# Moving a causal mix from VectorE to GpSimd, with the rational gate's numerator by Horner's rule from PSUM

### What is the reference?

```python
def attn(x, weight_gen):                       # x (2, 4096, 192), weight_gen (2, 4096, 8 heads, 7 taps)
    w = softmax(weight_gen, axis=-1)
    x_pad = six zero rows in front of each batch's x
    out[b, s, h, :] = sum over k of w[b, s, h, k] * x_pad[b, s + k, h, :]      # heads of 24 channels

def ffn1(x, w_in, w_out):                      # (8192, 192) -> 2048 -> 192
    h = x @ w_in
    return (h * (1.0 / (1.0 + np.exp(-h)))) @ w_out

def ffn2(x, w_in, w_out, a, b):
    h = x @ w_in
    P = a[0] + a[1] * h + a[2] * h**2 + a[3] * h**3
    Q = 1.0 + np.abs(b[0]) * np.abs(h) + np.abs(b[1]) * h**2
    return (P / (Q + 1e-06)) @ w_out

out = ffn2(ffn1(attn(x, weight_gen)))
```

### What was edited?

The mix of block 0 stays on VectorE, before the loop. The mixes of blocks 1 to 15 are the same operations in the same order on GpSimd. From block 2 on they come in six groups, each of which waits for a semaphore of the second network: groups 0, 2 and 4 for the end of a denominator, groups 1, 3 and 5 for the end of a scaled abs, in both cases after which VectorE's numerator is next. The numerator was u = slope * sq, then u = (h * -a1) + u; it is now u = slope * h, then u = (u + -a1) * h, so both operations read h from PSUM and the first waits for abs rather than for the square. At odd steps VectorE's denominator now stands ahead of both numerator operations instead of between them. ScalarE's square no longer waits for the first numerator operation, and in the last block ScalarE makes the slope before the abs.

```diff
--- before.py
+++ after.py
@@ -242,6 +242,54 @@
 
             return 2 * (1 + [lo <= i < hi for lo, hi in WIN_CUTS[0]].index(True))
 
+        XLOADS = 1 + BATCH
+
+        def x_loaded(b):
+
+            return 16 * XLOADS if isinstance(b, int) and b == 0 else b * 16 + 16 * (2 * XLOADS - 1)
+
+        MIX = [("mult", 0), ("mult", 1), ("mult", 2)]
+        for k in range(1, K):
+            MIX.append(("add", k))
+            if k + 2 < K:
+                MIX.append(("mult", k + 2))
+
+        MIX_PACE = [0, 2, 4, 6, 8, 11]
+
+        def mix(eng, b, paced=False):
+
+            rows = xc[:, :].rearrange("p (r d) -> p r d", d=D)
+            eng.wait_ge(s_x, x_loaded(b))
+            base = b * (len(MIX) - 1)
+            for at, (op, k) in enumerate(MIX):
+                if paced and at in MIX_PACE:
+                    step = MIX_PACE.index(at)
+                    eng.wait_ge(s_den if step % 2 == 0 else s_abs, (b - 2) * STEPS + step + 1)
+                if op == "mult":
+                    dst = mixed[:, :, :] if k == 0 else prod[:, k % 2, :, :]
+                    if k > 2:
+                        eng.wait_ge(s_mix, base + MIX.index(("add", k - 2)) + 1)
+                    w = taps[:, bass.ds(b * J, J), :, k:k + 1].rearrange("p t h k -> p (t h) k")\
+                        .to_broadcast([P, J * H, G])
+                    eng.tensor_tensor(
+                        dst.rearrange("p j (h g) -> p j h g", g=G),
+                        rows[:, k:k + J, :].rearrange("p j (h g) -> p j h g", g=G),
+                        w.rearrange("p (t h) g -> p t h g", t=J), ALU.mult).then_inc(s_mix, 1)
+                else:
+                    need = max(MIX.index(("mult", k)), MIX.index(("mult", 0)), MIX.index(("add", k - 1)) if k > 1 else 0)
+                    eng.wait_ge(s_mix, base + need + 1)
+                    if k < K - 1:
+                        eng.tensor_tensor(mixed[:, :, :], mixed[:, :, :], prod[:, k % 2, :, :], ALU.add)\
+                            .then_inc(s_mix, 1)
+                    else:
+                        when(eng, s_t1, b)
+                        m = mixed[:, :, :].rearrange("p (c q) d -> p c q d", q=2)
+                        v = prod[:, k % 2, :, :].rearrange("p (c q) d -> p c q d", q=2)
+                        eng.tensor_tensor(heads(attn), m[:, :, :, 0:P], v[:, :, :, 0:P], ALU.add)\
+                            .then_inc(s_attn, 1)
+                        eng.tensor_tensor(tails(attn), m[:, :, :, P:D], v[:, :, :, P:D], ALU.add)\
+                            .then_inc(s_attn, 1)
+
         @block.sync
         def _(sp):
             def load_x(b):
@@ -300,12 +348,12 @@
             pool.wait_ge(s_ident, 1)
             pool.affine_select(out=ident[:, :], in_=ident[:, :], compare_op=ALU.not_equal, fill=1.0,
                                base=0, pattern=[[-1, P]], channel_multiplier=1).then_inc(s_ident, 1)
-
-        XLOADS = 1 + BATCH
-
-        def x_loaded(b):
-
-            return 16 * XLOADS if isinstance(b, int) and b == 0 else b * 16 + 16 * (2 * XLOADS - 1)
+            pool.wait_ge(s_attn, 2)
+            pool.wait_ge(s_tap_dve[1], 6)
+            mix(pool, 1)
+            pool.wait_ge(s_tap_dve[2], 6)
+            with pool.Fori(2, NB) as b:
+                mix(pool, b, paced=True)
 
         @block.tensor
         def _(pe):
@@ -486,7 +534,6 @@
                 n = b * STEPS + i
                 act.wait_ge(s_in2, n + 1)
                 when(act, s_den, n - 1)
-                when(act, s_m1, n - 1)
                 nc.scalar.activation(sq[:, i % 2, :], flat(hidden2(b, i)), ACT.Square).then_inc(s_sq, 1)
 
             def slope(b, i):
@@ -590,12 +637,12 @@
                 root_squared(b - 1, STEPS - 2)
                 before = (b - 1, STEPS - 1)
                 square(*before)
+                slope(*before)
                 scaled_abs(*before)
-                slope(*before)
                 for i in range(STEPS):
                     square(b, i)
+                    slope(b, i)
                     scaled_abs(b, i)
-                    slope(b, i)
                     if i == 0:
                         estimate([before])
                     estimate([(b, i)])
@@ -632,17 +679,15 @@
 
                 n = b * STEPS + i
                 u = num[:, i % 4, :]
-                dve.wait_ge(s_sq, n + 1)
                 dve.wait_ge(s_lin, n + 1)
-                nc.vector.tensor_tensor(u, u, sq[:, i % 2, :], ALU.mult).then_inc(s_m1, 1)
+                dve.wait_ge(s_abs, n + 1)
+                nc.vector.tensor_tensor(u, u, flat(hidden2(b, i)), ALU.mult).then_inc(s_m1, 1)
 
             def numerator_end(b, i):
 
-                n = b * STEPS + i
                 u = num[:, i % 4, :]
-                dve.wait_ge(s_m1, n + 1)
-                dve.wait_ge(s_abs, n + 1)
-                nc.vector.scalar_tensor_tensor(u, flat(hidden2(b, i)), aneg[:, 1:2], u, ALU.mult, ALU.add)\
+                dve.wait_ge(s_m1, b * STEPS + i + 1)
+                nc.vector.scalar_tensor_tensor(u, u, aneg[:, 1:2], flat(hidden2(b, i)), ALU.add, ALU.mult)\
                     .then_inc(s_num, 1)
 
             def denominator(b, i):
@@ -672,48 +717,6 @@
                     dve.wait_ge(s_t1, NB)
                 nc.vector.scalar_tensor_tensor(gate2(b, i), num[:, i % 4, :], aneg[:, 0:1], den[:, i % 4, :],
                                                ALU.add, ALU.mult).then_inc(s_g2, 1)
-
-
-
-            MIX = [("mult", 0), ("mult", 1), ("mult", 2)]
-            for k in range(1, K):
-                MIX.append(("add", k))
-                if k + 2 < K:
-                    MIX.append(("mult", k + 2))
-            MIX_LOTS = [0, 3, 5, 7, 9, 11, len(MIX)]
-
-            def mix(b, lot):
-                rows = xc[:, :].rearrange("p (r d) -> p r d", d=D)
-                lo, hi = MIX_LOTS[lot:lot + 2]
-                if lo == 0:
-                    dve.wait_ge(s_x, x_loaded(b))
-                base = b * (len(MIX) - 1)
-                for at in range(lo, hi):
-                    op, k = MIX[at]
-                    if op == "mult":
-                        dst = mixed[:, :, :] if k == 0 else prod[:, k % 2, :, :]
-                        if k > 2:
-                            dve.wait_ge(s_mix, base + MIX.index(("add", k - 2)) + 1)
-                        w = taps[:, bass.ds(b * J, J), :, k:k + 1].rearrange("p t h k -> p (t h) k")\
-                            .to_broadcast([P, J * H, G])
-                        nc.vector.tensor_tensor(
-                            dst.rearrange("p j (h g) -> p j h g", g=G),
-                            rows[:, k:k + J, :].rearrange("p j (h g) -> p j h g", g=G),
-                            w.rearrange("p (t h) g -> p t h g", t=J), ALU.mult).then_inc(s_mix, 1)
-                    else:
-                        need = max(MIX.index(("mult", k)), MIX.index(("mult", 0)), MIX.index(("add", k - 1)) if k > 1 else 0)
-                        dve.wait_ge(s_mix, base + need + 1)
-                        if k < K - 1:
-                            nc.vector.tensor_tensor(mixed[:, :, :], mixed[:, :, :], prod[:, k % 2, :, :], ALU.add)\
-                                .then_inc(s_mix, 1)
-                        else:
-                            when(dve, s_t1, b)
-                            m = mixed[:, :, :].rearrange("p (c q) d -> p c q d", q=2)
-                            v = prod[:, k % 2, :, :].rearrange("p (c q) d -> p c q d", q=2)
-                            nc.vector.tensor_tensor(heads(attn), m[:, :, :, 0:P], v[:, :, :, 0:P], ALU.add)\
-                                .then_inc(s_attn, 1)
-                            nc.vector.tensor_tensor(tails(attn), m[:, :, :, P:D], v[:, :, :, P:D], ALU.add)\
-                                .then_inc(s_attn, 1)
 
             def taps_dve(lot, after_exp):
 
@@ -753,9 +756,9 @@
                         split_lo(h1, xa_hi[0], xa_lo[0], xb_hl[0], b + 1, s_x1_hi, s_x1_lo)
                     if i > 0 and have(b - 1):
 
-                        numerator_start(b - 1, i - 1)
                         if i % 2 == 1:
                             denominator(b - 1, i - 1)
+                        numerator_start(b - 1, i - 1)
                         numerator_end(b - 1, i - 1)
                         if i % 2 == 0:
                             denominator(b - 1, i - 1)
@@ -768,8 +771,6 @@
                         split_lo(y1, xa_hi[1], xa_lo[1], xb_hl[1], b - 1, s_x2_hi, s_x2_lo)
                     if i == 0 and have(b - 2):
                         denominator(b - 2, STEPS - 1)
-                    if 0 < i < len(MIX_LOTS) and have(b + 1):
-                        mix(b + 1, i - 1)
                     if late(b - 1) and i == STEPS - 1:
                         pass
                     elif i % 2 == 1:
@@ -831,8 +832,7 @@
 
             taps_dve(0, False)
             taps_dve(0, True)
-            for lot in range(len(MIX_LOTS) - 1):
-                mix(0, lot)
+            mix(dve, 0)
             split_win_lo(0, 0)
```

### What does the profiler show before the change?

One profiled execution on the slowest core, in us unless ns is written; L12 is line 12 of the kernel. 1 busy time (PEld: TensorE's weight loads), 2 busy tenths in 40 slices (PEclk: granted clock), 3 DMA queues, 4 the chain that ended last, 5 costly groups with the idle time before them and its releaser, 6 DMA issues.

```text
span 1327.3 us, 18041 instructions
## 1 busy us (share of the span) xinstructions
PE 1284.5 (97%) x6848; PEld 1170.4 (88%) x6848; DVE 1193.9 (90%) x1149; ACT 1009.5 (76%) x1012; POOL 1.7 (0%) x8
## 2 busy tenths in 40 slices
PE   2999999999999999999999999999999999999888
PEld 2888999999999999999999999999999999999777
DVE  6979898989989899898999989899898999987997
ACT  3467877877877877877877877877877877878975
POOL 0000000000000000000000000000000000000000
PEclk9999999999999999999999999999999999999989
DMA  9400000000000000000000000000000000000000
GB/s 255 106 6 4 28 12 30 12 30 0 12 30 12 30 0 12 30 12 30 12 30 0 12 30 12 30 0 13 28 12 30 12 30 0 12 0 13 1 0 24
DMA packets 10373, 31.46 MB, mean 24 GB/s; under 512 B 1013, under 2 KB 5491, under 8 KB 9713
## 3 DMA queue, kind: packets, MB, share of 16 engines
q1 hardware_dynamic: 10352, 31.19, 7.6%
HBM read 24.89 MB, written 6.29 MB: 23 GB/s over the span
## 4 chain that ended last, share of the span: by engine, by line
PE 92%; ACT 3%; DVE 2%; issue 1%; DMA 1%; SPq 0%; DVEq 0%; ACTq 0%
PE y L350 48%; PE h L339 42%; DMA num<-in_moe_w_in_dram 1%; DVE den L654 1%; PE y L317 1%; PE h L317 0%; ACT inv L515 0%; ACT L482 0%; DVE num L637 0%; ACT num L500 0%; PE y L339 0%; ACT g L482 0%; DVE den L661 0%; DVE num L645 0%; PE y L319 0%
## 5 line engine op out<-in xcount | busy, mean ns | idle before, releaser
L350 PE MATMUL y<-wout,g 128*128 128x192 f32 x2048 | 353.6, 326 | 1.5 <-ACT g L482 1.5
L350 PEld LDWEIGHTS y<-wout,g 128*128 128x128 f32 x2048 | 338.0, 190 | 10.7 <-ACT g L482 1.9
L350 PE MATMUL y<-wout,num 128*128 128x192 f32 x1920 | 331.7, 326 | 1.7 <-DVE num L673 1.5
L350 PEld LDWEIGHTS y<-wout,num 128*128 128x128 f32 x1920 | 315.2, 190 | 2.4 <-DVE num L673 1.8
L482 ACT ACTIVATE g<-h 128x1024 f32<-128x1024 f32 x128 | 131.4, 1027 | 168.1 <-PE h L339 161.7
L637 DVE TENSOR_TENSOR num<-num,sq 128x1024 f32<-128x1024 f32 x128 | 156.4, 1222 | 68.2 <-ACT num L500 68.2
L339 PE MATMUL h<-x_a_hi,win_a_hi 128*128 128x512 f32 x504 | 176.8, 432 | 11.1 <-DVE num L645 6.0
L490 ACT ACTIVATE sq<-h 128x1024 f32<-128x1024 f32 x124 | 126.7, 1022 | 66.5 <-PE h L339 66.0
L661 DVE SCALAR_TENSOR_TENSOR den<-den,inv 128x1024 f32<-128x1024 f32 x127 | 150.0, 1218 | 27.7 <-ACT inv L520 27.7
L654 DVE SCALAR_TENSOR_TENSOR den<-sq,babs,den 128x1024 f32<-128x1024 f32 x128 | 163.6, 1278 | 1.7 <-ACT den L507 1.2
L645 DVE SCALAR_TENSOR_TENSOR num<-h,aneg,num 128x1024 f32<-128x1024 f32 x124 | 158.9, 1282 | 3.0
(11 more groups left out here) (82 smaller groups left out, 1043.3 us busy)
## 6 DMA issues: line engine op xcount, KB each, us to landing
late_g<-in_x_dram SPq DMA_DIRECT2D x14, 960.0 KB
out_dram<-y2s SPq DMA_DIRECT2D x15, 384.0 KB, 2.3
wout<-in_moe_w_out_dram SPq DMA_DIRECT2D x2, 1536.0 KB, 22.7
late_g<-in_weight_gen_dram SPq DMA_DIRECT2D x1, 1568.0 KB, 23.5
num<-in_moe_w_in_dram SPq DMA_DIRECT2D x1, 1024.0 KB, 10.6
num<-in_moe_w_in_dram SPq DMA_DIRECT2D x2, 512.0 KB, 14.7
den<-in_moe_w_in_dram SPq DMA_DIRECT2D x1, 1024.0 KB, 11.9
den<-in_moe_w_in_dram SPq DMA_DIRECT2D x2, 512.0 KB, 17.4
```

Of the source, the lines that this page charges most:

```text
L350: last = nc.tensor.matmul(y[:, j // 2, (j % 2) * D:(j % 2 + 1) * D], g[:, q * NT + j * P:q * NT + (j + 1) * P], wout[n][:, f, :], start=(f ...
```

### How fast was the old version?

| | |
|---|---|
| median of 3 runs | 1329.83 us (1324.86 to 1330.82) |
| span of the profiled execution | 1327.3 us |
| PE busy | 1284.5 us, 97% |
| DVE busy | 1193.9 us, 90% |
| ACT busy | 1009.5 us, 76% |
| POOL busy | 1.7 us, 0% |
| chain that ended last | PE 92%, ACT 3%, DVE 2% |
| mean granted TensorE clock | 0.996 of full speed |

### What happened to the run time?

Slower: a run takes 1.5% more time than it did.

The changed kernel takes 1348.24 us (1345.56 to 1352.84) beside 1330.32 us for the kernel before in the same comparison: ratio 1.0152, 95% interval 1.0113 to 1.019. It is slower by 1.5%, 3 us above the forecast time and inside the range.

What follows compares the result with a forecast made beforehand. The prediction took TensorE, with no idle time in the steady part, to bound the kernel. It summed 1329.8 - 2 + 13 + 3 + 1 = about 1345 us, range 1330 to 1368.

Steps and rivals of the forecast that it cites:

- 13 + 3 + 1 - 2 us: Terms added to 1329.8 us: late numerator at last steps 13, other steps 3, GpSimd 1, first block's gain -2.
- That TensorE bounds the loop, so the mix's time on VectorE is worth nothing: Steady part: TensorE busy 400.00 of 400.00 us, so moving 13 VectorE operations a block to GpSimd gives back nothing.
- That the numerator comes 0.8 to 1.0 us late at the last step: Last step of each of 15 blocks: numerator's end, behind abs, delays TensorE's next input projection; 12 to 15 us in all.
- 3 us for the other steps: Steps other than a block's last: slack of about the same size, should mostly hold; 3 us allowed.
- 2 us gained in the first block: First block, where VectorE still feeds TensorE: moving the mix gives back perhaps 2 us.
- GpSimd 0 to 1 us a block: GpSimd's mix, about 25 us of a block, must end its last group before the transposes; 0 to 1 us allowed.
- another blocked VectorE operation: Rival: VectorE blocked once more a block by one operation, 1.9 us, giving 1370 us; chance 15%.

### Why was the prediction right?

**The main cause.** The change loses 1.54 us in each of the 13 blocks of the loop (79.58 to 81.12 us from one block to the next), 20.0 us in all; with -3.0 us at the start and +2.1 us at the end that is the 19 us between the two spans (1327.3 and 1346.3 us). At the last step of a block VectorE may touch h only after ScalarE's abs, which ends late there, and then has three operations to make (1.28, 1.22 and 1.28 us) before TensorE may write the next h into the same PSUM tile. TensorE waits 0.97 us each time, 12.6 us in all. With 12 of the 13 mix operations left out in the loop the block stayed at 81.1 us, so GpSimd's work is not what costs in this kernel. With the mix left on VectorE and only the numerator and the orders changed, TensorE waited in the same place (1.0 us, 13 times). With ScalarE's square put ahead of its split of x, which brings abs forward by 0.66 us, the waits fell from 1.0 to 0.3 us and the kernel from 1348.2 to 1340.0 us.

Of the 1.54 us a block, 1.10 are lost at the last step and 0.43 at step 4. The forecast of 1345 us came within 3 us of the measured time, and part of that is luck: the terms of the sum were 13 + 3 + 1 - 2 us and came out as 14.3 (last step), 5.6 (other steps), 0 (GpSimd), -3.0 (start) and +2.1 (end, not in the sum). The mechanism and the direction did not hang on that.

**That TensorE bounds the loop, so the mix's time on VectorE is worth nothing.** Right. VectorE's busy time fell by 96 us and the kernel got slower. A run with the mix alone moved, in any of three forms, took 1343.0 to 1351.5 us, beside 1325.5 to 1327.4 us for the kernel before.

**That the numerator comes 0.8 to 1.0 us late at the last step, from the durations of the kernel before.** Right: TensorE idles for 0.97 us. Two slips nearly cancel. I counted 15 blocks, and 13 show the wait. And I left out the restart: TensorE's first ten matmuls after such a wait take 2.57 us instead of 2.28, some 0.3 us more each time. The kernel before had 0.17 us of that loss already, its two projections there taking 4.72 us instead of 4.55, so the numerator was not quite in time even then. From the first matmul of these projections to the output projection behind them are 5.96 us now and were 4.86, the 1.10 us above. In the chains of waits, start and us, before and after:

```profile
775.35 4.72 PE h L339 x20
```

```profile
786.73 2.57 PE h L387 x10
```

**3 us for the other steps.** Too small: 13 times 0.43 us, about 5.6 us, all at step 4. The chain of waits of the changed kernel, with start and us:

```profile
728.44 5.20 PE y L398 x32
...
754.19 1.29 DVE num L690
755.53 2.58 PE h L387 x10
758.11 5.20 PE y L398 x32
```

From one output projection to the third after it are 29.67 us, where the kernel before has 29.24:

```profile
730.50 5.20 PE y L350 x32
...
759.74 5.20 PE y L350 x32
```

At step 4 ScalarE comes from draining y2, and again the numerator's two operations stand behind abs. The numerator ends at 755.5 us, just as TensorE wants to start: TensorE idles for 0.09 us only, and the restart costs 0.3 us though the wait is hardly visible.

**2 us gained in the first block.** The profiles show 3.0 us (72.9 to 69.8 us to the first transposes of y1s, the first network's output). But the other runs with block 1's mix on GpSimd reached them at 69.3 to 72.4 us and one at 76.9 us, and those with it on VectorE at 71.3 and 71.4 us. The gain is not told apart from how such starts scatter.

**The end.** Not in the sum, and worth 2.1 us. From the last of those transposes to the end the kernels with the old numerator and ScalarE's old order in the last block took 76.9 to 78.3 us, and those with the new order there 79.2 to 81.7 us. The form of the numerator is not what does it: with the square read again but the wait for abs and the orders kept, it was 81.3 us. Wait and orders were not tried apart.

**GpSimd 0 to 1 us a block, and as a rival another blocked VectorE operation.** In the changed kernel 0: VectorE is blocked for about 24 of 400 us (328.66 us busy, 304.96 us with 12 of the 13 mix operations left out), some 5 us a block and more than the rival's 1.9, but the blocked operations are off the path. GpSimd itself was busy for 24 us a block, where about 25 had been estimated. But the rival was no idle worry. With the mix alone on GpSimd and the old numerator, the first numerator operation took 2.86 us instead of 1.23 beside a GpSimd operation of 1.83 us, and the kernel took 1343.0 us; with no groups at all in the changed kernel it took 1430.4 us. The form that reads h twice avoids the collision at that step (1.22 us beside a GpSimd operation of 1.84 us), and pays for it with the wait for abs. Either half alone is slower too: the mix alone moved 80.95 us a block, the numerator and the orders alone changed 81.54 us a block and 1358.1 us in all. And there was no free way among those tried: released later, GpSimd's last addition was late for the transposes by 1.7 us; released earlier with more in a group, VectorE's reciprocal pairs took up to 5.33 us instead of 2.5.

**Left open.** The wait for abs by itself was not taken away in any run with the new numerator. What is known is the wait and the new form without the denominator's new place: with the denominator back between the two numerator operations a block took 81.70 us and the kernel 1361.6 us, with three waits on the numerator in each block. So the wait and the new form cost 2.1 us a block together, and the new place gives 0.6 us of it back. What the new place would do without the wait is not known.

### What carries over to other kernels?

Where one engine is busy for the whole of a loop (400.00 of 400 us here), taking work off another gains nothing, and what must be checked is when each of the shared buffers comes free: find the step at which its last reader already ends just in time, and add up what the change puts in front of it. In these runs work moved to GpSimd blocked VectorE operations with two SBUF inputs until its own operation was over (1.63 us of a 1.83 us operation in the clearest case), so put it beside operations that read one input from PSUM, and check what that form of them must wait for. Judge a loop by its period in the trace: it was constant to 0.1 us here, while the start scattered by up to 7 us and the whole time by some us.

### What did the runs show of the hardware that was not expected?

- A blocked operation shows no idle time in front of it. It shows as a longer duration: 2.86 instead of 1.23 us on VectorE, 1.70 instead of 0.72 us on GpSimd. An engine's busy time therefore grows by what it was blocked.
- Two streams of such operations alternate, one by one: with no groups at all, pairs on VectorE took 4.9 to 5.3 us instead of 2.4 to 2.5, and GpSimd's additions 2.79 instead of 1.85.
- TensorE restarts slower after a wait, even one of under 0.1 us: ten matmuls took 2.58 us instead of 2.28, at a granted clock of 1.00. Of the 0.3 us some 0.16 are overlap that is lost, since the trace gives a matmul 0.39 us and starts one every 0.23 us. The rest is the first recorded pair, 0.57 us to the next one instead of 0.45.
- After a wait of 2.3 to 2.5 us the granted clock could fall to the lower of its two levels for up to 4 us (a recorded pair 1.05 us instead of 0.62, in nine blocks of the run with no groups). After the waits of up to 2.0 us in that loop it did not.
- Undisturbed, GpSimd's multiplication of 768 elements took 1.55 us and its addition 1.85, against 0.95 on VectorE for either: a factor of 1.6 to 1.9.
